# Moving the next quad's scores ahead of the output and attention products in each step of the first block

## What was changed

In every step but the first, the four score matmuls of the present quad stand right behind the pair of hidden products. Before, they stood at the end of the step, behind the output product and the attention products. The other engines' programs are unchanged.

```diff
                     hidden_pair(c, i)
+                    if more and i == 0:
+                        scores(c + 1, 0)
                     if i >= 1:
+                        if more:
+                            scores(c + 1, i)
                         block1_out(c, i - 1)
                         if more:
                             attend(c + 1, i - 1)
-                    if more:
-                        scores(c + 1, i)
                 block1_out(c, AB_TILES - 1)
```

## The computation

```python
# attention with gates, a recurrence over t (4 batches x 8 heads, 768 steps, dim 40)
C = f_stab * C + i_stab * outer(v_t, k_t);  n = f_stab * n + i_stab * k_t
y_t = sigmoid(o_t) * (C @ q_t) / max(|n . q_t|, 1)
...
# first block, 3072 tokens, model 320, hidden 1024
a = x @ w1;  b = x @ w2;  h = a * b @ w3;  x = h @ w_out
# second block, hidden 768
h = max(x @ w1, x @ w2, x @ w3);  out = h @ w_out
```

## Baseline

| what | value |
|---|---|
| time, median of three | 684.14 us (683.98, 684.14, 685.26) |
| span of the profiled execution | 683.6 us |
| TensorE matmul busy | 675.2 us, 99% |
| VectorE busy | 399.6 us, 58% |
| ScalarE busy | 291.6 us, 43% |
| GpSimd busy | 133.1 us, 19% |
| share of TensorE in the chain that ended last | 96% |
| granted TensorE clock | 1.000 |
| all waits of TensorE that the view of waits lists | 3.7 us |

### Profiler output for the unedited kernel

One profiled execution on the slowest core, in us unless ns is written; L12 is line 12 of the kernel. 1 busy time (PEld: TensorE's weight loads), 2 busy tenths in 40 slices (PEclk: granted clock), 3 DMA queues, 4 the chain that ended last, 5 costly groups with the idle time before them and its releaser, 6 DMA issues.

```text
span 683.6 us, 10708 instructions
## 1 busy us (share of the span) xinstructions
PE 675.2 (99%) x3487; PEld 566.1 (83%) x3487; DVE 399.6 (58%) x857; ACT 291.6 (43%) x610; POOL 133.1 (19%) x161
## 2 busy tenths in 40 slices
PE   8999999999999999999999999999999999999997
PEld 6798888888888888888888888888888888888785
DVE  7589988744766724667743676753566743322423
ACT  1666766424555322645422665422645422222211
POOL 4433333330243200134200043200023100000000
PEclk9999999999999999999999999999999999999999
DMA  7888775261455210545410355410154100100001
GB/s 235 271 246 233 179 204 162 60 172 39 120 133 153 70 38 1 143 125 123 117 38 0 97 130 145 126 38 0 57 139 124 45 0 1 39 0 1 0 1 38
DMA packets 39078, 65.71 MB, mean 96 GB/s; under 512 B 4180, under 2 KB 21908, under 8 KB 39044
## 3 DMA queue, kind: packets, MB, share of 16 engines
q1 hardware_dynamic: 38532, 64.57, 34.7%
q10 hardware_dynamic: 512, 0.70, 0.3%
HBM read 58.00 MB, written 4.03 MB: 91 GB/s over the span
## 4 chain that ended last, share of the span: by engine, by line
PE 96%; DMA 2%; DVE 1%; ACT 0%; issue 0%; SPq 0%; DVEq 0%; ACTq 0%
PE ring L579 56%; PE acc L579 24%; PE ybank L579 10%; PE sbank L579 3%; DMA qk_s<-in_qkT 1%; PE tbank L579 1%; PE tbank L686 1%; DMA w1o_raw<-in_wout 1%; DVE gm L1201 0%; DVE hid L1220 0%; ACT gm L882 0%; SPq L372 0%; DVEq L73 0%; ACT left L882 0%; ACT stage L882 0%
## 5 line engine op out<-in xcount | busy, mean ns | idle before, releaser
L579 PE MATMUL ring<-x1T,mx_hi 128*128 128x512 f32 x432 | 152.7, 394 | 0.5 <-ACT left L882 0.5
L579 PE MATMUL ring<-xT,ab_hi 128*128 128x512 f32 x384 | 136.6, 396 | 0.0
L535 POOL TENSOR_TENSOR decay_s<-decay_s,causal 128x512 f32<-128x512 f32 x41 | 54.4, 1328 | 345.5 <-DMA qk_s<-in_qkT 334.6
L882 ACT ACTIVATE gm<-hid 128x512 fp32r<-128x512 f32 x84 | 53.1, 632 | 160.1 <-DVE hid L1220 123.5
L579 PE MATMUL acc<-gm,wp 128*128 128x512 f32 x384 | 96.9, 395 | 0.0
L579 PEld LDWEIGHTS ring<-x1T,mx_hi 128*128 128x128 f32 x432 | 81.1, 188 | 18.5 <-ACT left L882 0.9
L882 ACT ACTIVATE left<-ring 128x512 f32<-128x512 f32 x84 | 50.0, 595 | 90.8 <-PE ring L579 90.7
L1201 DVE TENSOR_TENSOR gm<-hid,gm 128x512 fp32r<-128x512 f32 x84 | 59.5, 708 | 47.1 <-ACT gm L882 47.1
L579 PEld LDWEIGHTS acc<-gm,wp 128*128 128x128 f32 x384 | 71.7, 188 | 16.0
L579 PEld LDWEIGHTS ring<-xT,ab_hi 128*128 128x128 f32 x384 | 72.2, 188 | 14.8 <-DVE hid L1208 0.3
L579 PE MATMUL ring<-x1T,mx_lo 128*128 128x512 f32 x216 | 84.1, 389 | 0.0
(11 more groups left out here) (165 smaller groups left out, 952.6 us busy)
## 6 DMA issues: line engine op xcount, KB each, us to landing
qk_s<-in_qkT SPq DMA_DIRECT2D x40, 480.0 KB
decay_s<-phi_d SPq DMA_DIRECT2D x41, 256.0 KB, 4.4
kg_s<-in_kg SPq DMA_DIRECT2D x40, 160.0 KB, 5.5
vn_s<-in_vn SPq DMA_DIRECT2D x48, 84.0 KB, 2.0
w_raw<-in_w3T SPq DMA_DIRECT2D x7, 512.0 KB, 5.7
out_y<-stage SPq DMA_DIRECT2D x11, 256.0 KB, 2.2
c_st<-c_part SPq DMA_DIRECT2D x24, 105.0 KB
stage<-in_wmax SPq DMA_DIRECT2D x6, 384.0 KB, 4.1
```

What stands on the lines that cost most here:

```text
L535: pool.tensor_tensor(d4, d4, causal[:].unsqueeze(1).broadcast_to([P, HQ, L]), ALU.add).then_inc(s["masked"], 1)
L579: return pe.matmul(o, l, r, start=start, stop=stop)
L882: return act.activation(o, i, ACT.Copy)
```

## Forecast, written ahead of the run

The prediction took TensorE, busy 99% of the span, to bound the kernel. It summed 684.14 - 1.2 (last steps) + 1.7 (chunk 0's body) = 684.6 us, range 683.3 to 686.4.

## On the chip

Run time stayed within half a per cent, up by 0.5%.

The changed kernel takes 688.15 us (median of ten executions, 685.26 to 688.68) where the kernel before, beside it, takes 684.23 us (683.79 to 685.67). The ratio is 1.005 with a 95% interval of 1.0038 to 1.0063: it is slower by about 0.5%. Run once more later, beside the kernel before on one chip, it gave 1.0037 (1.0021 to 1.0053). Of the ten executions of that repetition one took 834.15 us at a granted clock of 0.754, and its figures are those of the other nine.

The account below looks back on a forecast made before the run.

Parts of the forecast that it names:

- In chunk 0's body the scores must wait 1.7 us, once: Chunk 0's body: quad 2's keys ready at 77.29, pair ends at 75.58; scores wait, later quads find keys ready: +1.7 us.
- In later bodies the keys are ready some 0.6 us before the pair ends, so no wait: Bodies behind chunk 0's: split keys ready some 0.6 us before the hidden products end, so moved scores add no wait.
- The last step of four bodies gets 0.29 us shorter: Last step: early weighing lets the evacuation end about 0.7 us earlier, attention products no longer held; -1.2 us in all.
- The handovers of the small matmuls cost the same: Steps 1 to 6: scores save 0.09 us behind a large product, paid back at the first large matmul after attention; neutral.
- Strongest way to the other side: holds in chunk 0's body add up, 687.4 us: Chunk 0's body: ScalarE and VectorE slip along with TensorE, three holds of 1.5 us or so; slower had chance 0.25.

## Looking back

### Why the prediction was wrong

The main cause of the measured time: the moved scores reach TensorE before VectorE has finished splitting the keys of their quad into a high and a low part, and TensorE, which runs in order, is held there with the ready output product behind it. In the profile of the changed kernel this holds it for 5.0 us in all, of which 2.0 us come back elsewhere, 1.1 of them in the last steps of the bodies. With the scores put behind the output product, but still ahead of the attention products, the holds were gone and the kernel took 683.25 us beside 684.77 for the kernel before. With the early scores only in the steps where keys are in time (steps 3 to 7 of the bodies behind chunk 0's) it took 682.74 us. In what follows, the pair is the 16 hidden products at the head of a step, and the weighing is VectorE's multiplication of a quad's scores by the decay.

The prediction was 684.6 us, 683.3 to 686.4; measured were 688.15 us.

- *In chunk 0's body the scores must wait 1.7 us, once.* The body grew by 1.58 us, close to the 1.4 predicted (a wait of 1.7 less 0.3 in the last step), but not as was said, and the closeness is luck: in the repetition it grew by 2.17 us, and with the move in this body alone by 2.4. It was held three times, 1.01, 0.42 and 0.74 us, 2.2 us in sum, and not in step 2, which the wait was worked out for. A later TensorE did not make all later keys timely. In step 3 VectorE, which takes up a hidden tile only when TensorE has finished it, had its work on weights and scores to do first and was done with the keys at 84.58, the pair at 84.31. In step 5 the rows came late, as each quad's load is issued behind the values of the quad before, and those wait for the attention products, which slip along with TensorE.
- *In later bodies the keys are ready some 0.6 us before the pair ends, so no wait.* This is the step that failed: the sum had no term for it. The 0.6 us was read from steps in the middle of a body and taken for all. In the trace of the kernel before, in step 1 of chunk 2's body, the keys were done at 280.98, the pair at 280.83; in step 2 they were done at 289.03 and the pair at 288.40. Step 1 comes too soon behind step 0, and step 2 needs rows whose load is released only by the weighing of quad 0 in step 1. These holds came to 1.06, 1.18, 0.38 and 0.2 us in the four later bodies, 2.8 us, most of the 3.55 us by which the prediction was off. In the repetition they came to 2.5 us. With the move in only those two steps of these bodies the kernel took 687.49 us beside 684.61.
- *The last step of four bodies gets 0.29 us shorter.* It did: 11.32 to 11.05 us, 0.27 us each. The evacuation that the attention products waited for now ends 0.7 us before they start.
- *The handovers of the small matmuls cost the same.* In sum right: a step that isn't held takes 7.57 us, before 7.59. The working was not: it set the first large matmul behind attention products, 0.32 us, against 0.23 inside a product, but behind scores, where it stood before, it took 0.28. The scores give back 0.08 us, the pair costs some 0.03 more and the output product 0.04.
- *Strongest way to the other side: holds in chunk 0's body add up, 687.4 us.* The holds did add up, and in step 3 for the reason given, that VectorE slips along with TensorE. But they came to 2.2 us in chunk 0's body, not 4.5, and the time came out above 687.4 us because about as much again or more lay in the later bodies (2.8 us; 2.5 beside 2.7 in the repetition). That possibility was given no price.

The time also spreads more than before, 685.3 to 688.7. Part of it can be seen in the traces: in chunk 2's body of the changed kernel the rows of quad 2 reach ScalarE 6.8 us after the weighing of quad 0 has ended, and in chunk 3's 6.0 us, where step 2 wasn't held. Before, no matmul depended on those tenths. That this makes up the whole spread is argued, not shown.

### What to carry to other kernels

An instruction that moves forward on an engine that runs in order brings its waits forward with it, and what stood in front of it now stands behind. So for each moved instruction compare, in the trace of before, the end of its last input with its new place, in every kind of step: the first ones, those whose data come from memory, and those with extra work, not the steady one alone. If some other ready work can stay in front of it (here one output product of 1.86 us), the gain remains and the holds go.

And before a producer is moved up to cure such a hold, look at what it pushes back: moving the split of one quad ahead delayed the weighing that releases a load, the hold of step 2 grew in every body, in chunk 2's from 0.79 to 1.48 us, and the kernel went to 693.32 us.

### What the runs showed of the hardware

VectorE's operations that split queries and keys got slower when GpSimd had begun an operation before them. In step 2 of chunk 2's body of the changed kernel an operation of 0.68 us took 1.14 us and the next one 0.94 us, while GpSimd ran one operation until 290.52 and another until 291.38. The two VectorE operations ended at 291.07 and 291.94, 0.55 and 0.56 us behind these ends. So it looks as if VectorE had waited for the end of the GpSimd operation and then done its work in one piece. In the kernel before, the same two operations show it too: GpSimd ends at 287.62 and 288.49, VectorE at 288.17 and 289.03. Where VectorE was first, GpSimd was slow instead. In chunk 0's body of the changed kernel:

```profile
75.10 0.68 DVE L1136 TENSOR_TENSOR q_st<-qk_s,q_st 120x512 fp32r<-120x512 f32 x1
...
75.12 1.58 POOL L546 TENSOR_TENSOR kw_s<-kg_s,gcol 128x160 f32<-128x160 f32 x1
...
75.70 0.68 DVE L1131 TENSOR_TENSOR k_st<-qk_s,k_st 120x512 fp32r<-120x512 f32 x1
```

In step 3 of chunk 2's body the same GpSimd operation takes 0.46 us. Here it ended at 76.70, 0.32 us behind VectorE's second operation, and both of VectorE's kept their 0.68 us. In the first case, too, GpSimd's second operation took 0.91 us, to 0.31 us behind the end of VectorE's first. The Trainium skill, "SBUF — State Buffer", section "Who interferes with whom", says that VectorE instructions with two inputs in SBUF contend with GpSimd instructions that read SBUF, over a shared port pair that is an exclusive lock. The traces agree, by the ends above.

This made the keys of step 2 of chunk 2's body some 0.7 us later than two operations of 0.68 us would have. They were late by 0.57 us, so by this estimate that step would not have been held without GpSimd. No run took GpSimd's work away.

The scores took 0.39 to 0.40 us right behind a large product, 0.48 us behind the attention products, and 0.49 to 0.50 us when they had been held, on top of the hold. The Trainium skill, "TensorE: Matmul & The Clock Gate", section "Step-by-step: what each phase is for", says that TensorE loads the next weights while the present matmul runs; the 0.1 us fit a first weight load that hides behind a large matmul in one case and not in the others. No run here took the two apart.

TensorE's granted clock fell once within the bodies, in the kernel with quad 1 split earlier. TensorE had been held for 1.80 us. Then eight 128x512 matmuls took 3.48 us instead of 1.90, and the granted clock of this stretch was 0.51, its lower level, 1.2 GHz. That the hold brought it about is not shown: the kernel before also had single executions at a mean granted clock of 0.996, which took 690.26 and 690.14 us.
